# Turning keys with VectorE and a trip through memory instead of TensorE

### What is the reference?

```python
# attention: B, H, S, D = 4, 8, 768, 48
for t in range(S):
    cur = einsum('bhd,bhe->bhde', u * k[t], v[t])
    y[t] = einsum('bhd,bhde->bhe', r[t], state + cur)
    state = w[t][..., None] * state + einsum('bhd,bhe->bhde', k[t], v[t])
x = y as (B * S, 384)
# first pass, then second pass, both 384 -> 2048 -> 384 over 3072 tokens
h = x @ w_in;  x = (h * clip(h + 3, 0, 6) / 6) @ w_out
h = x @ w_in2; out = (h * sigmoid(h)) @ w_out2
```

### What was edited?

In units 4 to 23 the keys are turned in 32x32 blocks by VectorE (`TURNED`). SyncE writes the result to a buffer in device memory, waits for it, and reads it back in four transfers with the blocks in their places, in runs of 32 numbers. TensorE's `turn` and ScalarE's copy go; the first four units keep them. The loads of a unit are split into three functions, so that trips and loads alternate on the queue. At the seam of the passes ScalarE copies the sums before it rounds the second tile, and weight chunks 6 and 7 are split in slots 3 and 8 of the second pass. The token-major data of the fifth unit (unit 4) is loaded earlier. The banks of a visit are four instead of five.

```diff
-        SCAN, FORWARD, OWN, TURN, SCORES, MASK, OUTER, KEEP, VALUES, STATE, XHI, XLO = range(12)
+        SCAN, TURNED, FORWARD, OWN, MIDDLE, SCORES, MASK, OUTER, KEEP, VALUES, STATE, XHI, XLO = range(13)
...
+        LATE_CHUNKS = {3: CHUNKS + 6, 8: CHUNKS + 7}
...
-            pieces += [(b, k) for b in range(B) if forwards[b] == slot for k in (FORWARD, OWN)]
+            pieces += [(b, k) for b in range(B) if forwards[b] == slot for k in (TURNED, FORWARD, OWN)]
...
+            def load_tokens(step, b, free):
+                m = b % 2
+                rk, w, tm = units[m]
+                sp.wait_ge(y_full, free)
                 sp.dma_start(tm.rearrange("p x d -> p (x d)"),
                              rkv_tm[bass.ds(step * B + b, 1)].rearrange("o p n -> (o p) n")
                              ).then_inc(tm_loaded[m], 16)
+
+            def pass_keys(b, a):
+                m = b % 2
+                sp.wait_ge(keys_turned, a - B + 1)
+                sp.dma_start(passing[m], turned.rearrange("p i t -> p (i t)")).then_inc(keys_passed, 16)
+                sp.wait_ge(keys_passed, 16 * (a - B + 1))
+                blocks = passing[m].rearrange("(g j) (i t r) -> t j i g r", j=Q, i=PAIRS, r=Q)
+                for t in range(C // Q):
+                    sp.dma_start(keys_tok[m][t * Q:t * Q + Q, :].rearrange("j (i g r) -> j i g r", i=PAIRS, r=Q), blocks[t]
+                                 ).then_inc(keys_moved[m], 16)
...
+            load_tokens(1, 0, 2)
             load_raw(3)
...
+            def loads(c):
                 for b in range(B):
-                    load_unit(c + 1, b, B * (c + 1) + b)
+                    a = B * (c + 1) + b
+                    load_features(c + 1, b, a)
+                    load_tokens(c + 1, b, a if b == 0 else a - 1)
+                    if b < B - 1:
+                        load_decays(c + 1, b + 1, a + 1)
+                    pass_keys(b, a)
+                if not isinstance(c, int):
+                    load_decays(c + 2, 0, B * (c + 2))
...
             def unit(b, c):
                 a = B * (c + 1) + b
+                if isinstance(c, int) and b == 0:
+                    pool.wait_ge(wlo_done, 2)
                 own_products(b, a, c)
...
-            for j in range(2):
-                tile(FT * STEPS + j, j, ACT.Sigmoid)
-                if j == 0:
-                    whi(CHUNKS + 6)
+            tile(FT * STEPS, 0, ACT.Sigmoid)
+            gate(FT * STEPS + 1, 1, ACT.Sigmoid)
             sums_out(c)
-            whi(CHUNKS + 7)
+            ghi(FT * STEPS + 1, 1)
...
+                    if k == TURNED:
+                        dve.wait_ge(kt_done, a + 1)
+                        if some(a - B):
+                            dve.wait_ge(keys_passed, 16 * (a - B))
+                        nc.vector.transpose(turned, unit_keys[b % 2]).then_inc(keys_turned, 1)
                     if k == FORWARD:
                         forward(a, w)
...
-                    if k == TURN:
+                    if k == SCORES:
                         pe.wait_ge(masked, 2 * a)
-                        if b == 0:
-                            pe.wait_ge(xlo_done, a)
-                        turn(a, rk, banks[3])
-                    if k == SCORES:
                         if b == 0:
                             pe.wait_ge(added, 2 * a)
                         else:
-                            pe.wait_ge(kt_kept, a + 1)
                             pe.wait_ge(outer_kept, a - B)
                         raw_scores(a, rk, banks)
                     if k == OUTER:
                         pe.wait_ge(masked, 2 * a + 2)
                         pe.wait_ge(tm_loaded[b % 2], 16 * taken(b, c))
-                        outer(a, tm[:, 2, :], banks[2])
+                        pe.wait_ge(keys_moved[b % 2], 64 * taken(b, c))
+                        outer(a, keys_tok[b % 2], P, tm[:, 2, :], banks[2])
```

More of the change, by code:

```diff
@@ L69, in build @@
         tmp = sb("tmp", [P, max(tmp_words, B * DM)])
-        kt_tok = sb("kt_tok", [P, PAIRS * KROWS])
+        keys_tok = [sb(f"keys_tok{m}", [P, PAIRS * P]) for m in range(2)]
+        kt_tok = keys_tok[0][:, 0:PAIRS * KROWS]
+        passing = [nc.dram_tensor(f"passing{m}", (P, PAIRS * P), f32, kind="Internal").ap() for m in range(2)]
         fwd_add = sb("fwd_add", [KROWS, PAIRS * SEG])
@@ L98, in build @@
         rk_prod = tmp[0:KROWS, tmp_words - PAIRS * C:tmp_words].rearrange("p (i t) -> p i t", i=PAIRS)
+        turned = tmp[:, tmp_words - PAIRS * C:tmp_words].rearrange("p (i t) -> p i t", i=PAIRS)
         out_sb = tmp[:, 0:B * DM].rearrange("p (b d) -> p b d", b=B)
@@ L108, in unit_views @@
             return rk, w, tm
+        unit_keys = [unit_in[:, m * unit_words + PAIRS * C:m * unit_words + 2 * PAIRS * C].rearrange("p (i t) -> p i t", i=PAIRS)
+                     for m in range(2)]
         units = [unit_views(unit_in[:, 0:unit_words]), unit_views(unit_in[:, unit_words:2 * unit_words])]
@@ L139, in build @@
         h_ps, acc, att = bank[0:2], bank[2:5], bank[5:8]
-        run_banks = [[att[0], att[1], att[0], att[1] if b else att[2], att[2]] for b in range(B)]
+        run_banks = [att[0], att[1], att[0], att[2]]
         first_scores = [bank[5:7], bank[0:2]]
@@ L187, in build @@
         v_mid_done = sem("v_mid_done")
+        rows_filled = sem("rows_filled")
+        keys_turned = sem("keys_turned")
+        keys_passed = sem("keys_passed")
+        keys_moved = [sem(f"keys_moved{m}") for m in range(2)]
         v_mid_zeroed = sem("v_mid_zeroed")
@@ L241, in run_pieces @@
             pieces = [(b, SCAN) for b in range(B) if scans[b] == slot]
-            pieces += [(b, k) for b in range(B) if forwards[b] == slot for k in (FORWARD, OWN)]
+            pieces += [(b, k) for b in range(B) if forwards[b] == slot for k in (TURNED, FORWARD, OWN)]
             if slot in visits:
                 b = visits.index(slot)
-                pieces += [(b - 1, KEEP), (b, TURN), (b - 1, OUTER), (b - 1, VALUES), (b - 1, STATE), (b, SCORES), (b - 1, XHI), (b - 1, XLO), (b, MASK)]
+                pieces += [(b - 1, KEEP), (b, MIDDLE), (b - 1, OUTER), (b - 1, VALUES), (b - 1, STATE), (b, SCORES), (b - 1, XHI), (b - 1, XLO), (b, MASK)]
             return [(b, k) for b, k in pieces if 0 <= b < B]
@@ L257, in first_load @@
                 rk, w, v = firsts[b]
+                if b == 1:
+                    sp.wait_ge(rows_filled, 1)
                 sp.dma_start(w, w_fm[b]).then_inc(first_w_loaded[b], 16)
@@ L265, in first_load, with load_decays @@
                 sp.dma_start(v, rkv_tm[b, :, 2 * DM:3 * DM]).then_inc(first_v_loaded[b], 16)
-            def load_unit(step, b, a):
+            def load_decays(step, b, a):
                 m = b % 2
@@ L274, in load_unit, with load_features @@
                 sp.dma_start(w, w_fm[bass.ds(step * B + b, 1)].rearrange("o p n -> (o p) n")).then_inc(w_loaded[m], 16)
+            def load_features(step, b, a):
+                m = b % 2
+                rk, w, tm = units[m]
+                last = a - 1 if b == 0 else a - 2
                 sp.wait_ge(queries_read, last + 1)
@@ L277, in load_unit @@
                              rk_fm[bass.ds(step * B + b, 1)].rearrange("o p n -> (o p) n")).then_inc(rk_loaded[m], 16)
-                sp.wait_ge(y_full, last + 1)
+            def load_tokens(step, b, free):
+                m = b % 2
+                rk, w, tm = units[m]
+                sp.wait_ge(y_full, free)
                 sp.dma_start(tm.rearrange("p x d -> p (x d)"),
@@ L302, in _ @@
             sp.wait_ge(*split(2))
-            load_unit(1, 0, B)
-            load_unit(1, 1, B + 1)
+            load_decays(1, 0, B)
+            load_features(1, 0, B)
+            load_decays(1, 1, B + 1)
+            load_features(1, 1, B + 1)
+            load_tokens(1, 1, B + 1 - 1)
             load_raw(5)
+            pass_keys(0, B)
             load_raw(6)
-            load_unit(1, 2, B + 2)
+            load_decays(1, 2, B + 2)
+            pass_keys(1, B + 1)
+            load_features(1, 2, B + 2)
+            load_tokens(1, 2, B + 2 - 1)
             load_raw(7)
-            load_unit(1, 3, B + 3)
-            with sp.Fori(1, STEPS - 1) as c:
-                for b in range(B):
-                    load_unit(c + 1, b, B * (c + 1) + b)
+            load_decays(1, 3, B + 3)
+            pass_keys(2, B + 2)
+            load_features(1, 3, B + 3)
+            load_tokens(1, 3, B + 3 - 1)
+            pass_keys(3, B + 3)
+            load_decays(2, 0, B + 4)
+            def loads(c):
+                for b in range(B):
+                    a = B * (c + 1) + b
[6 more added lines that the diff above has]
+                    load_decays(c + 2, 0, B * (c + 2))
+            with sp.Fori(1, STEPS - 2) as c:
+                loads(c)
+            loads(STEPS - 2)
             sp.wait_ge(y_full, B * STEPS)
@@ L454, in keys_kept, with middle_kept @@
                     act.wait_ge(outer_full, a)
```

(43 more changed lines are left out.)

### What does the profiler show before the change?

The page is one execution under the profiler, slowest core; times in us unless marked ns, Lnnn a source line. Parts: engine busy times, 40 slices in busy tenths (PEclk is TensorE's granted clock), DMA queues, the critical chain, the costliest instruction groups (busy, mean ns, idle before and its releaser), DMA issues.

```text
span 900.5 us, 15032 instructions
## 1 busy us (share of the span) xinstructions
PE 893.1 (99%) x5690; PEld 743.4 (83%) x5690; DVE 465.6 (52%) x697; ACT 326.6 (36%) x571; POOL 124.7 (14%) x135
## 2 busy tenths in 40 slices
PE   9999999999999999999999999999999999999998
PEld 7778888888888888888888788888888888888897
DVE  8787656646655664666355542433342433342423
ACT  6744233333333233333345532232233232333222
POOL 2053233303322241233000000000000000000000
PEclk9999999999999999999999999999999999999999
DMA  9434121130304113011222000200200200200201
GB/s 273 149 117 140 53 74 58 59 104 10 103 10 114 57 57 103 11 57 47 106 69 75 33 1 1 35 1 1 35 0 0 35 0 0 35 0 0 36 1 36
DMA packets 44753, 47.12 MB, mean 52 GB/s; under 512 B 33584, under 2 KB 34736, under 8 KB 44720
## 3 DMA queue, kind: packets, MB, share of 16 engines
q1 hardware_dynamic: 44720, 46.66, 18.3%
HBM read 41.93 MB, written 4.72 MB: 52 GB/s over the span
## 4 chain that ended last, share of the span: by engine, by line
PE 91%; DVE 4%; issue 3%; ACT 1%; POOL 1%; DMA 0%; DVEq 0%; ACTq 0%; POOLq 0%
PE bank L793 14%; PE bank L795 14%; PE bank L794 14%; PE bank L817 13%; PE bank L819 13%; PE bank L818 13%; PE bank L848 2%; PE bank L868 2%; PE bank L876 1%; PE bank L829 1%; PE bank L831 1%; PE bank L830 1%; PE bank L857 1%; PE bank L840 1%; DVE tmp L611 1%
## 5 line engine op out<-in xcount | busy, mean ns | idle before, releaser
L793 PE MATMUL bank<-x_hi,w_hi 128*128 (+1 forms) x576 | 226.5, 393 | 0.0
L794 PE MATMUL bank<-x_lo,w_hi 128*128 (+1 forms) x576 | 224.4, 390 | 0.0
L795 PE MATMUL bank<-x_hi,w_lo 128*128 (+1 forms) x576 | 224.3, 389 | 0.0
L422 ACT CAST g_hi<-g 128x512 fp32r<-128x512 f32 x192 | 119.2, 621 | 285.9 <-PE bank L819 230.2
L817 PE MATMUL bank<-g_hi,w_hi 128*128 128x512 f32 x528 | 206.3, 391 | 1.2 <-ACT x L495 0.6
L819 PE MATMUL bank<-g_hi,w_lo 128*128 128x512 f32 x528 | 205.6, 389 | 0.0
L818 PE MATMUL bank<-g_lo,w_hi 128*128 128x512 f32 x528 | 205.4, 389 | 0.0
L591 DVE TENSOR_TENSOR g<-g,bank 128x512 f32<-128x512 f32 x96 | 66.0, 687 | 231.4 <-ACT g L416 231.4
L598 DVE TENSOR_TENSOR g_lo<-g,g_hi 128x512 fp32r<-128x512 f32 x192 | 142.3, 741 | 1.0 <-ACT g_hi L422 1.0
L793 PEld LDWEIGHTS bank<-x_hi,w_hi 128*128 128x128 f32 x576 | 108.1, 188 | 24.3 <-issue 0.2
L795 PEld LDWEIGHTS bank<-x_hi,w_lo 128*128 128x128 f32 x576 | 108.1, 188 | 22.7
(11 more groups left out here) (95 smaller groups left out, 675.8 us busy)
## 6 DMA issues: line engine op xcount, KB each, us to landing
unit_in<-rkv_tm SPq DMA_DIRECT2D x20, 576.0 KB, 5.7
unit_in<-rk_fm SPq DMA_DIRECT2D x22, 448.0 KB, 4.0
unit_in<-w SPq DMA_DIRECT2D x9, 768.0 KB, 4.2
x<-w SPq DMA_DIRECT2D x7, 768.0 KB, 8.5
unit_in<-w_fm SPq DMA_DIRECT2D x23, 226.2 KB, 4.9
out<-tmp SPq DMA_DIRECT2D x60, 64.0 KB, 2.2
x<-rk_fm SPq DMA_DIRECT2D x2, 448.0 KB, 9.2
out<-tmp SPq DMA_DIRECT2D x4, 192.0 KB, 1.9
```

The source lines that it names most:

```text
L422: nc.scalar.copy(g_hi[:, p, :], g[:, p, :]).then_inc(ghi_done, 1)
L793: nc.tensor.matmul(h_ps[j % 2][:, :], wh, xh, start=k == 0, stop=False)
L794: nc.tensor.matmul(h_ps[j % 2][:, :], wh, xl, start=False, stop=False)
L795: last = nc.tensor.matmul(h_ps[j % 2][:, :], wl, xh, start=False, stop=k == KT - 1)
```

### What were the times without the change?

| what | value |
|---|---|
| time, median of 3 | 904.32 us (901.48 to 905.51) |
| profiled execution: time, span | 902.21 us, 900.5 us |
| TensorE busy | 893.1 us, 99% of the span |
| VectorE busy | 465.6 us, 52% |
| ScalarE busy | 326.6 us, 36% |
| GpSimd busy | 124.7 us, 14% |
| granted TensorE clock | 1.00 in every slice |
| TensorE's share of the chain that ended last | 91% |
| store of an output block, 64 KB, issue to landing | 2.2 us, median |
| load of a unit's token-major data, 576 KB | 5.7 us, median |

### Did it help?

Faster: a run takes 0.9% less time than it did.

The changed kernel took 893.94 us (median of 7 runs, 893.15 to 897.97) against 902.73 us before (901.41 to 905.51). The ratio is 0.991, with a 95% interval of 0.9886 to 0.9933, so the change is worth 8.1 us by the ratio and 8.8 us by the medians. Some executions show a mean granted clock of 0.994 to 0.998 and take 2 to 4 us longer than those at 0.999 or 1.0. At that clock ten executions of the kernel before, run beside the experiments, spanned 899.6 to 901.0 us, and of the changed kernel the profiled one spanned 893.3 us and four others 891.4 to 891.8.

What follows compares the result with a forecast made beforehand. The prediction took TensorE, busy for 99% of the span, to bound the kernel. Turns at 10 us plus waits of 0.56 and 0.6 us made about 11 us, nearly all kept: 894 us, range 891 to 900.

Steps and rivals of the forecast that it cites:

- The turns: Four key turns leave TensorE in each of the 20 later units, 0.48 us per unit, taken as 10 us saved.
- The fifth unit and the seam: TensorE loses two waits: 0.56 us for GpSimd at the fifth unit's scores, 0.6 us for ScalarE's copies at the seam.
- VectorE's added 14 us of transposes hide: One 128x512 transpose per unit, 0.69 us each, fits on VectorE, idle 106.3 us ahead of first-pass gate products.
- The trip through memory hides: Write and four reads of a unit's keys take 5 to 7 us, within two slots or more, over 8 us.
- VectorE waits one or two us for the decayed keys: Before the forward scan in some units; VectorE's next rounding has about 2 us before TensorE's sums need it.
- The loads behind the trip come late: Rival: queue stops per trip, TensorE waits about 1.3 us in 20 units, 26 us, ending at 919 us; slower: chance 0.07.

### Why was the prediction right?

The time forecast was 894 us and the measured one 893.94. That they agree to 0.1 us is luck. The forecast started from 904.32 us, and the kernel before has a median of 902.73 with more runs; it took off 10.3 us, where the measured gain is 8.8 by the medians. Inside that gain the terms erred in opposite ways.

The main cause is the work taken off TensorE. It is busy for 99% of the span before and after, and each of the 20 visits (the slots of the loop in which TensorE works on a unit) lost 0.39 us once the four key turns had left it: 7.8 us in all. These lengths are distances between the ends of TensorE's hidden products, one per tile, and the "span of tile ends" below is the time from the first of them to the last: 855.57 us before, 847.22 after. With the turns left on TensorE and only the seam and the fifth unit changed, the kernel took 900.2 us; with the turns moved as well, 893.94. The two traces add up: 7.8 us for the turns, 2.4 for the seam and the fifth unit and 0.2 in one tile besides, less 2.0 us of new stalls, make 8.4, and the span of tile ends fell by 8.35.

- *The turns, forecast at 10 us.* Right in mechanism, too large in size: 7.8 us. The forecast took the distance from the first turn to the product behind it, 0.48 us, which makes 9.6 us, and rounded up towards 11.0, the busy time of the 80 turns. The product that now comes first after the layer's products starts 0.32 us after the last of these, where the turn had started after 0.23, so 0.09 us of each visit stays; the cause of the longer step isn't shown. What a removed group is worth is the length of the whole tile with and without it.
- *The fifth unit and the seam, forecast at about 1.2 us together.* They gave 2.4 us in the run that had only these two parts. The fifth unit's tile lost 0.83 us (forecast 0.56). The seam lost 1.58 us (forecast 0.6): beside the 0.60 us wait for the copies of the sums, TensorE waited 0.43 us one tile later, for a rounding that stood behind the splitting of the second weight chunk, which the change moved away too. The forecast counted one of the two, and a wait's tile lost more than the wait itself (0.85 and 0.73 us against 0.60 and 0.43).
- *VectorE's added 14 us of transposes hide.* Right: the kernel with neither transposes nor trip had a span of tile ends of 845.18 us, and the one with both, but with the decayed keys made first, 844.94.
- *The trip through memory hides, 5 to 7 us.* Right for the keys: TensorE never waited for them. The size was the upper end of the forecast or above it: the write landed in 2.0 us and each read in 2.6, but the four reads are issued 0.7 us apart, and a whole trip took 6.4 to 8.1 us, median 7.0. What didn't hide is what the trip did to the loads behind it, below.
- *VectorE waits one or two us for the decayed keys in some units, with about 2 us of room before TensorE feels it.* This step failed, in the size of the wait and in its path. VectorE waited in 12 of 20 units, 25.9 us in all and 3.2 us at most. The room was about as forecast: nine waits of 1.2 to 2.2 us reached TensorE nowhere, while those of 3.1 and 3.2 us, and one of 2.2 us right behind the first of these, did. But it didn't reach TensorE by the rounding that the forecast looked at, but by ScalarE: its copy of the outer product, which frees the bank that the scores need, stood behind a rounding that waited for VectorE. This gave back 2.0 us in the profiled execution, and about 1.3 us by the spans of the others. With the decayed keys made first, or with no trip on the queue, all of it vanished.
- *The loads behind the trip come late, forecast as the way to 919 us.* The lateness was real: a load asked for at 111.0 us was asked for at 131.4. But it touched three visits by 0.3 to 0.9 us each, not 20 by 1.3.
- *Not in the forecast.* In the profiled execution the first tile ended 1.16 us later than in the one before. Programs with the same or nearly the same opening ended it at 32.84, 33.23, 33.95 and 36.08 us, so this varies by execution and isn't shown to be the change's. Four other executions of the changed kernel spanned 1.5 to 1.9 us less than the profiled one, so the 8.35 us between the two traces' spans of tile ends is one pair's figure and not the gain of every execution.

The forecast gain was 10.3 us, the measured one 8.1 by the ratio of the runs and 8.8 by the medians.

### What carries over to other kernels?

Where one engine is busy all the time, work moved off it pays, even if it grows on the way: 7.8 us of TensorE's time became 14 us of VectorE's and 100 transfers, at no cost to TensorE but the stretched visits, and these went with the order of two steps on GpSimd. Price the removed group by the length of its stretch with and without it, since the neighbours inherit its start. When a dependent pair of transfers joins a queue that works in order, list what stands behind it, and on each engine put what another engine waits for (here the decayed keys) ahead of what depends on the latest data.

### What did the runs show of the hardware that was not expected?

The time at which TensorE's clock rises is not the same in executions whose programs open alike. The 18 warm-up products ahead of the work tell it. Before, and after:

```profile
1.39 6.44 PE L913 MATMUL bank<-fwd_add 112*128 112x256 f32 x18 [1.39 <-POOL fwd_add L336]
```

```profile
1.39 7.33 PE L985 MATMUL bank<-fwd_add 112*128 112x256 f32 x18 [1.39 <-POOL fwd_add L394]
```

The same 18 records last 6.44 and 7.33 us: by the clock records of the traces the granted clock stood at 2.4 GHz from 6.1 us on in the one and from 7.9 us on in the other, and a record takes 0.63 us before the rise and 0.38 us after it. The 0.89 us between them are most of the 1.16 us by which the first tile came later. In one execution, of the kernel without the trip, the clock also fell for most of the 8 us from 19 us on (0.57 on average), behind 10 us in which TensorE was busy for 9.06, and the first tile ended 2.1 us later still than in the second of these. What decides between these isn't shown by these runs.

VectorE's transpose took 0.71 us for 128x512 numbers from on-chip memory, and 0.69 us from the accumulation banks. The Trainium skill, VectorE: DVE Perf Modes (The three transpose paths), says that this path turns 32x32 blocks only; the change is built on just that, with the blocks put in place by the reads. Reads in runs of 128 bytes landed in 2.6 us for 64 KB each while other loads ran, and with the writes they doubled the packets of the kernel (44753 to 89874), while the queue's share of the 16 engines rose only from 18.3% to 23.6%.
